# Low-part pass of the 64-row remainder: 64 contraction rows, two weights side by side in two row tiles

**Profiler page.** One profiled execution on the slowest core, in us unless ns is written; L12 is line 12 of the kernel. 1 busy time (PEld: TensorE's weight loads), 2 busy tenths in 40 slices (PEclk: granted clock), 3 DMA queues, 4 the chain that ended last, 5 costly groups with the idle time before them and its releaser, 6 DMA issues.

```text
span 683.6 us, 10708 instructions
## 1 busy us (share of the span) xinstructions
PE 675.2 (99%) x3487; PEld 566.1 (83%) x3487; DVE 399.6 (58%) x857; ACT 291.6 (43%) x610; POOL 133.1 (19%) x161
## 2 busy tenths in 40 slices
PE   8999999999999999999999999999999999999997
PEld 6798888888888888888888888888888888888785
DVE  7589988744766724667743676753566743322423
ACT  1666766424555322645422665422645422222211
POOL 4433333330243200134200043200023100000000
PEclk9999999999999999999999999999999999999999
DMA  7888775261455210545410355410154100100001
GB/s 235 271 246 233 179 204 162 60 172 39 120 133 153 70 38 1 143 125 123 117 38 0 97 130 145 126 38 0 57 139 124 45 0 1 39 0 1 0 1 38
DMA packets 39078, 65.71 MB, mean 96 GB/s; under 512 B 4180, under 2 KB 21908, under 8 KB 39044
## 3 DMA queue, kind: packets, MB, share of 16 engines
q1 hardware_dynamic: 38532, 64.57, 34.7%
q10 hardware_dynamic: 512, 0.70, 0.3%
HBM read 58.00 MB, written 4.03 MB: 91 GB/s over the span
## 4 chain that ended last, share of the span: by engine, by line
PE 96%; DMA 2%; DVE 1%; ACT 0%; issue 0%; SPq 0%; DVEq 0%; ACTq 0%
PE ring L579 56%; PE acc L579 24%; PE ybank L579 10%; PE sbank L579 3%; DMA qk_s<-in_qkT 1%; PE tbank L579 1%; PE tbank L686 1%; DMA w1o_raw<-in_wout 1%; DVE gm L1201 0%; DVE hid L1220 0%; ACT gm L882 0%; SPq L372 0%; DVEq L73 0%; ACT left L882 0%; ACT stage L882 0%
## 5 line engine op out<-in xcount | busy, mean ns | idle before, releaser
L579 PE MATMUL ring<-x1T,mx_hi 128*128 128x512 f32 x432 | 152.7, 394 | 0.5 <-ACT left L882 0.5
L579 PE MATMUL ring<-xT,ab_hi 128*128 128x512 f32 x384 | 136.6, 396 | 0.0
L535 POOL TENSOR_TENSOR decay_s<-decay_s,causal 128x512 f32<-128x512 f32 x41 | 54.4, 1328 | 345.5 <-DMA qk_s<-in_qkT 334.6
L882 ACT ACTIVATE gm<-hid 128x512 fp32r<-128x512 f32 x84 | 53.1, 632 | 160.1 <-DVE hid L1220 123.5
L579 PE MATMUL acc<-gm,wp 128*128 128x512 f32 x384 | 96.9, 395 | 0.0
L579 PEld LDWEIGHTS ring<-x1T,mx_hi 128*128 128x128 f32 x432 | 81.1, 188 | 18.5 <-ACT left L882 0.9
L882 ACT ACTIVATE left<-ring 128x512 f32<-128x512 f32 x84 | 50.0, 595 | 90.8 <-PE ring L579 90.7
L1201 DVE TENSOR_TENSOR gm<-hid,gm 128x512 fp32r<-128x512 f32 x84 | 59.5, 708 | 47.1 <-ACT gm L882 47.1
L579 PEld LDWEIGHTS acc<-gm,wp 128*128 128x128 f32 x384 | 71.7, 188 | 16.0
L579 PEld LDWEIGHTS ring<-xT,ab_hi 128*128 128x128 f32 x384 | 72.2, 188 | 14.8 <-DVE hid L1208 0.3
L579 PE MATMUL ring<-x1T,mx_lo 128*128 128x512 f32 x216 | 84.1, 389 | 0.0
(11 more groups left out here) (165 smaller groups left out, 952.6 us busy)
## 6 DMA issues: line engine op xcount, KB each, us to landing
qk_s<-in_qkT SPq DMA_DIRECT2D x40, 480.0 KB
decay_s<-phi_d SPq DMA_DIRECT2D x41, 256.0 KB, 4.4
kg_s<-in_kg SPq DMA_DIRECT2D x40, 160.0 KB, 5.5
vn_s<-in_vn SPq DMA_DIRECT2D x48, 84.0 KB, 2.0
w_raw<-in_w3T SPq DMA_DIRECT2D x7, 512.0 KB, 5.7
out_y<-stage SPq DMA_DIRECT2D x11, 256.0 KB, 2.2
c_st<-c_part SPq DMA_DIRECT2D x24, 105.0 KB
stage<-in_wmax SPq DMA_DIRECT2D x6, 384.0 KB, 4.1
```

The lines of the kernel that those rows point to most:

```text
L535: pool.tensor_tensor(d4, d4, causal[:].unsqueeze(1).broadcast_to([P, HQ, L]), ALU.add).then_inc(s["masked"], 1)
L579: return pe.matmul(o, l, r, start=start, stop=stop)
L882: return act.activation(o, i, ACT.Copy)
```

**Timings so far.**

| | before |
|---|---|
| median of 3 runs | 684.25 us |
| span of the profiled execution | 683.6 us |
| granted TensorE clock, mean | 1.00 |
| TensorE (PE) busy | 675.2 us, 99%, 3487 matmuls |
| VectorE (DVE) busy | 399.6 us, 58% |
| ScalarE (ACT) busy | 291.6 us, 43% |
| chain that ended last | PE 96%, DMA 2%, DVE 1% |
| `ring<-xT,ab_rem` (both remainder passes) | 192 matmuls, mean 390 ns |
| `left<-ring` copy, ACT | mean 595 ns |
| `gm<-hid` copy, ACT | mean 632 ns |
| `hid<-left,ring` product, DVE | mean 685 ns |
| `gm<-hid,gm` low part, DVE | mean 708 ns |
| `decay_s` exponential, ACT | mean 393 ns, four to a head group |

**Computes.**

```python
attn_out = _attn_ref(q, k, v, i_gate, f_gate, o_gate)      # (4, 8, 768, 40) float32
x = attn_out.transpose(0, 2, 1, 3).reshape(3072, 320)
h = (x @ w1) * (x @ w2) @ w3                               # first block, d_ff 1024
x1 = h @ w_out
h2 = np.maximum(np.maximum(x1 @ u1, x1 @ u2), x1 @ u3)     # second block, d_ff 768
return h2 @ u_out
```

**Patch.** For pairs 1 to 7 of each chunk of the first block, both sides' first seven matmuls run first. Then two matmuls of 64 contraction rows each multiply the high part of the remainder's weights with the low part of the activations: side 0 on rows 0 to 63 into `ring0`, side 1 on rows 64 to 127 into `ring1`. For this `ab_rem` of side 1 is laid the other way about, low part in rows 0 to 63 and high part in rows 64 to 127, and the subtraction that makes the low parts is in two pieces of 64 rows x 512 columns instead of one of 64 x 1024. The low x low product of the remainder is no longer in these pairs. Side 0 now gives its signal behind side 1's seven matmuls. Pair 0 and the second block keep their order.

```diff
--- before.py
+++ after.py
@@ -342,8 +342,13 @@
                 last = eng.tensor_tensor(parts[:, :, MODEL + REM:WIDE], raw[:, :, 0:2 * P],
                                          f32(hi[:, :, 0:2 * P]), ALU.subtract)
             else:
-                rows = slice(REM, P) if t == 2 else slice(0, P)
-                last = eng.tensor_tensor(lo, raw[rows], f32(hi[rows]), ALU.subtract)
+                if kind == "ab" and t == 2:
+                    for side in range(2):
+                        rows, half = slice((1 - side) * REM, (2 - side) * REM), slice(side * (w // 2), (side + 1) * (w // 2))
+                        last = eng.tensor_tensor(hi[rows, half], raw[rows, half], f32(hi[rows, half]), ALU.subtract)
+                else:
+                    rows = slice(REM, P) if t == 2 else slice(0, P)
+                    last = eng.tensor_tensor(lo, raw[rows], f32(hi[rows]), ALU.subtract)
             last.then_inc(s["part_pool"] if n in pool_pieces else s["part_done"], 1)
 
         block = ctx.enter_context(nc.Block())
@@ -686,7 +691,25 @@
                     last = pe.transpose(dst[:, b * L:(b + 1) * L], y_s[:, b, u * P:(u + 1) * P], ident[:])
                 last.then_inc(s["turned"], 1)
 
+            def paired(c, i):
+
+                for side in range(2):
+                    n = 2 * i + side
+                    cols, dst = ab_cols(side, i), ring[n % 2]
+                    ring_freed(pe, c, n - 2)
+                    for t in range(2):
+                        mm(dst[:], ab_hi[:, t, cols], xT[:, t, 0, :], t == 0, False)
+                        mm(dst[:], ab_lo[:, t, cols], xT[:, t, 0, :], False, False)
+                        mm(dst[:], ab_hi[:, t, cols], xT[:, t, 1, :], False, False)
+                    mm(dst[:], ab_rem[:, cols], xT[:, 2, 0, :], False, False)
+                for side in range(2):
+                    rows = slice(side * REM, (side + 1) * REM)
+                    mm(ring[side][:], ab_rem[rows, ab_cols(side, i)], xT[rows, 2, 1, :], False, True).then_inc(s["ring_full"], 1)
+
             def hidden_pair(c, i):
+                if i >= 1:
+                    paired(c, i)
+                    return
                 for side in range(2):
                     n = 2 * i + side
                     if n < 2:
```

**Outcome.** Run time went up by 1.3%.

| | before | after |
|---|---|---|
| median | 684.40 us (683.57 to 684.57, 4 runs) | 692.89 us (692.71 to 695.84, 4 runs) |
| ratio to before | | 1.0129, 95% interval 1.0104 to 1.0153 |
| span of the profiled execution | 683.6 us | 694.1 us |
| its granted clock | 1.000 | 0.997 |

The change made the kernel 8.5 us slower.

A forecast was written before the change was run, and what follows sets the result against it. TensorE was taken as the bound (96% of the chain of waits). Per pair 0.28 to 0.34 us lost against 0.228 won, 42 x (0.05 to 0.11) = 2 to 5 us slower, taken as 3.5: 687.8 us, range 675.5 to 692.0.

The forecast's parts named there:

- Direction and mechanism: Pairs 1 to 7, first block: two row-tile changes a pair lose 0.28 to 0.34 us against 0.228 won; slower, chance 0.60.
- the saved pass: In each of 42 pairs, two 64-row matmuls wholly side by side save one pass of 0.228 us, 9.6 us in all.
- The size of one change: Entering or leaving the row tile: successor streams 0.37 us behind a 512-column pass instead of 0.228, 0.14 us more each.
- the load in the open: At a row-tile change, a matmul takes 0.06 us longer, as if its weights were loaded in the open; from 32-row matmuls.
- The second tile: In the 64-row passes of a pair, the second tile's weights cost up to 0.06 us.
- The later signal: Later `left` copy, between pair 7's end and its output product: little cost; only the last chunk may stall some 0.4 us.
- The strongest rival: 64-row passes: nothing drains, both tiles stream together, time near 675.5 us; no chance of its own, faster had 0.30.
- The rule that the prediction took from the Trainium skill: At each row-tile change on TensorE: changing the tiling mode drains the engine; no size of its own.

**Why the prediction was wrong.**

**Direction and mechanism held.** A matmul of 64 contraction rows uses half of the array's height, a row tile. The prediction said that the two changes of row tile in a pair, in and out, cost more than the pass that is saved. With a 64-row pass of its own for each side, four changes a pair, the kernel took 718.35 us, 33.6 us more than before over 84 stays: 0.40 us for one stay in the row tile (in and out). With 96 rows, a smaller number of rows but no row tile, it took 685.93 us (ratio 1.0015, interval 0.9993 to 1.0037). The main cause of the 8.5 us is therefore 42 stays of about 0.40 us, of which the saved pass of 0.228 us gives back only a little over half: 42 x 0.176 = 7.4 us.

**The size of one change was off: this is the step that failed.** The prediction put it at 0.14 us: the next weights start to load 0.31 us behind the start of the full pass, the load in the open takes 0.06 more, and the 0.228 us that lie between two full passes anyway are taken off. The start of the load was right: in the trace after, the 64-row weights are loaded 0.32 us behind the start of the full pass, 0.07 us before its end. The size of the load was not. A full 512-column pass is recorded with 0.39 us and one behind a change of tile with 0.50, so the load in the open is 0.11 us, and a change costs 0.43 - 0.228 = 0.20 us. The 0.06 had been read off 32-row matmuls between 96- and 128-row ones, as 0.30 against their usual 0.24 us. But short matmuls follow each other every 0.08 to 0.11 us, so their usual time seems to hold part of a weight load already (an estimate from the recorded times: 0.02 us of it for 96 columns, 0.04 for 128). With the 64-row pair put in front of the scores, a short matmul behind it was again only 0.06 us longer (0.33 against 0.27), while a full one is 0.11 longer. What is measured on short matmuls was carried over to long ones without taking out what the short ones pay anyway. So the term that was mis-sized is the change, 0.20 us and not 0.14.

**The second tile is free.** The prediction allowed up to 0.06 us a pair for the second tile's weights. Both passes together were recorded with 0.50 us, one alone also with 0.50 (0.49 to 0.50), and with both in the same tile the kernel took 702.39 us, 9.5 more than with them in two. Taken together, the pair loses 0.176 us and not 0.05 to 0.11, and 42 pairs lose 7.4 us where 2 to 5 were forecast. The Trainium skill (TensorE: Matmul & The Clock Gate, Part 3: Packing small matmuls) gives about 4 ns between the starts of passes in different tiles; the trace agrees as far as its 0.01 us go.

**The later signal was judged rightly for the last chunk only.** Side 0 now signals behind side 1's matmuls. The prediction saw room in all chunks but the last, and some 0.4 us of waiting there; the 0.4 is in no term of its sum. With the new order alone, all passes at 128 rows, the kernel took 685.82 us (ratio 1.0013, interval 0.9993 to 1.0032), and in its last chunk the output products of pairs 6 and 7 took 4.23 us instead of 3.86. What it missed is a wait in chunks that have room: with the later signal an instruction of VectorE (`gate`, or the `y_s` behind it) can meet one of GpSimd on `decay_s` and is held up for about 1 us, and TensorE then waits up to 0.90 us for `heads`. That wait stands in the traces of all five kernels with the late signal and in none of the six without it; the changed kernel has it once. By chunks the first block of the changed kernel grew by 9.2 us in all: 7.4 for the stays, 0.4 for the last chunk's wait, 0.75 for that of `heads`, 0.45 for a wait for a transfer in the first chunk, and 0.3, nearly all of it in the last chunk, that stays open. The traces are of single executions; how often the timed ones had the two single waits is not known.

**The strongest rival did not hold.** It said that nothing drains at 64 rows and the time is 675.5 us. Its half about the two tiles was right, its half about the drain wrong. The rule that the prediction took from the Trainium skill (TensorEngine Tiling (Array Packing), Key Properties, that a change of tiling mode drains the engine) agrees with the trace: the next weight load starts 0.32 us behind the last full pass instead of being hidden under it.

**The range was set too low.** It ended at 692.0, 3 us above the 689 that its sum gave at most (0.11 us a pair); the measured time was 692.89. The short matmuls bounded the load in the open from below only; one behind a full pass had not been read anywhere, and the range should have allowed for it.

**What to carry to other kernels.**

Where TensorE is the bound and passes follow each other without a gap, a stay in another row tile costs a fixed 0.40 us (here 0.20 in, 0.20 out), the same with 256 and with 512 columns, and inside it two 64-row passes in different tiles, to different banks, cost one stream. It pays only when one stay saves at least two full passes of 0.228 us, and then barely (0.05 us a stay; with one saved pass 0.18 us are lost); collect the small passes of several outputs in one stay, which would need as many free banks as outputs (more than two were not run), or leave them at full height, where 96 or 128 rows cost the same. Moving the stay next to short matmuls does not hide it: with 36 stays instead of 42 the kernel then took 689.7 and 692.2 us, both above the 684.8 of before, and a pair still lost 0.13 to 0.14 us.

**What was not expected of the hardware.**

The change of tile is paid for by the neighbour as well: `acc<-gm,wp`, untouched by the change, went from 395 to 407 ns in the mean, because the first of its eight passes has its weights loaded in the open (0.50 instead of 0.39 us). Looking at the changed instructions alone finds half the cost.

An instruction of VectorE can be held up by one of GpSimd. The two that are held, `gate<-gate,den` and `y_s<-heads,gate`, usually take 0.32 us. While GpSimd made its product with `causal` (into `decay` or `decay_s`, 1.28 us) some of them took 1.3 to 1.5. The kernel before has 2 such long ones among 96, the changed kernel 11, all of them during that GpSimd instruction. Moving a signal by 1.6 us (seven passes of 0.228) moved VectorE's work onto it. So an engine with time to spare can still lengthen the kernel.

The wait of 0.90 us that came of one of them, in the middle of a run at full clock, was followed by some 3.4 us at a granted clock of 0.50 (passes recorded with 0.63 instead of 0.39 us). Both together cost about 2.3 us: 0.75 in this chunk's first block (62.90 against 62.15), and 1.6 in the second block behind it (47.2 against 45.6). Waits of 0.36 to 0.80 us at the same place in four other kernels were followed by no lower clock. The profiled execution of the changed kernel is 3 us above the shortest one of the same kernel, and this accounts for most of it.
